# Attention's q/k and k/v loads: two 256 KB transfers of 2 KB runs each, in place of one 512 KB transfer of 4 KB runs

### What is the reference?

```python
# attention, blocks along the sequence, all float32
intra = (qb @ kb.T * Dmask) @ vb
inter = (qb * lam_pow) @ kv_state
out[:, :, sl] = intra + inter
kv_state = lam_block * kv_state + (kb * rev_pow).T @ vb
# dense MLP on x = attention's rows, (1536, 512)
h = np.maximum(x @ w_in, 0.0)          # 512 -> 2048
x = (h * h) @ w_out                    # 2048 -> 512
# experts: e_idx = argmax(x @ w_gate), gated rows
h = np.maximum(x[mask] @ w1[e], 0.0)   # 512 -> 1024
ye = h @ w2[e]
out[mask] = gate_w[mask, None] * eom[mask, e, None] * ye
```

### Which lines change?

Each load of `qk_t` becomes a load of q and a load of k, and each load of `kv_n` a load of k's rows and one of v's rows. Source and destination are the same bytes as before. A transfer has 128 runs of 2 KB, one for each partition, where it had 128 runs of 4 KB. Both halves count on the semaphore that the whole counted on, and the waits for a slot go from 16 to 32 for each filling.

```diff
             def load_qk(n):
-                sp.dma_start(qk_t[:, n % (U * B)], qk_cols[n]).then_inc(qk_in[n % (U * B)], 16)
+                for part in range(2):
+                    sp.dma_start(qk_t[:, n % (U * B), part], qk_cols[n][:, part]).then_inc(qk_in[n % (U * B)], 16)
 
             def load_kv(n):
-                sp.dma_start(kv_n[:, n % (U * B)], kv_rows[n]).then_inc(kv_in[n % (U * B)], 16)
+                for part in range(2):
+                    sp.dma_start(kv_n[:, n % (U * B), part], kv_rows[n][:, part]).then_inc(kv_in[n % (U * B)], 16)
...
-                        pool.wait_ge(qk_in[sl], 16 * (i + 1))
+                        pool.wait_ge(qk_in[sl], 32 * (i + 1))
...
-                        pool.wait_ge(kv_in[sl], 16 * (i + 1))
+                        pool.wait_ge(kv_in[sl], 32 * (i + 1))
...
-            act.dma_start(qk_t[:, 0], qk_cols[0]).then_inc(qk_in[0], 16)
+            for part in range(2):
+                act.dma_start(qk_t[:, 0, part], qk_cols[0][:, part]).then_inc(qk_in[0], 16)
...
-                pe.wait_ge(qk_in[sl], 16 * (i + 1))
+                pe.wait_ge(qk_in[sl], 32 * (i + 1))
...
-                    pe.wait_ge(kv_in[sl], 16 * (i + 1))
+                    pe.wait_ge(kv_in[sl], 32 * (i + 1))
```

### What does the profiler show before the change?

The page is one execution under the profiler, slowest core; times in us unless marked ns, Lnnn a source line. Parts: engine busy times, 40 slices in busy tenths (PEclk is TensorE's granted clock), DMA queues, the critical chain, the costliest instruction groups (busy, mean ns, idle before and its releaser), DMA issues.

```text
span 522.4 us, 8875 instructions
## 1 busy us (share of the span) xinstructions
PE 513.8 (98%) x2978; PEld 422.6 (81%) x2979; DVE 271.6 (52%) x452; ACT 201.7 (39%) x329; POOL 72.3 (14%) x80
## 2 busy tenths in 40 slices
PE   8999999999999999999999999999999999999995
PEld 7887888888878888887888887778888888888884
DVE  7677444443422222243557455745665757993222
ACT  3445444433322122243334353126271728762121
POOL 7860000000000000000000200321213122222000
PEclk9999999999999999999999999999999999999998
DMA  8983423221300000181232317252837474951000
GB/s 333 408 297 95 128 80 117 85 70 39 135 1 1 1 0 1 51 312 40 82 106 96 129 69 253 92 162 83 311 115 280 136 263 161 355 219 43 24 20 2
DMA packets 27220, 67.89 MB, mean 130 GB/s; under 512 B 3184, under 2 KB 3312, under 8 KB 27188
## 3 DMA queue, kind: packets, MB, share of 16 engines
q1 hardware_dynamic: 24404, 59.33, 32.5%
q0 software_dynamic: 2640, 7.61, 4.1%
q10 hardware_dynamic: 144, 0.52, 0.3%
HBM read 59.05 MB, written 9.44 MB: 131 GB/s over the span
## 4 chain that ended last, share of the span: by engine, by line
PE 95%; DMA 2%; DVE 1%; POOL 1%; issue 0%; POOLq 0%; ACT 0%; SPq 0%; DVEq 0%
PE bank L1162 25%; PE bank L1245 25%; PE bank L1321 17%; PE bank L1334 16%; PE bank L1136 5%; PE bank L1208 2%; PE bank L1147 2%; DMA qk_t<-in_qk_cols 2%; PE bank L1198 1%; PE bank L1220 1%; PE bank L1268 1%; POOL le_mat L430 0%; DVE scale_in L1072 0%; POOLq L68 0%; DVE y L982 0%
## 5 line engine op out<-in xcount | busy, mean ns | idle before, releaser
L1162 PE MATMUL bank<-x,win 128*128 128x512 f32 x576 | 139.5, 392 | 0.0
L1245 PE MATMUL bank<-wout,hsplit 128*128 128x512 f32 x576 | 137.4, 389 | 0.0
L1162 PEld LDWEIGHTS bank<-x,win 128*128 128x128 f32 x576 | 107.1, 188 | 23.9 <-issue 2.0
L1245 PEld LDWEIGHTS bank<-wout,hsplit 128*128 128x128 f32 x576 | 108.1, 188 | 22.4
L1334 PE MATMUL bank<-wexp,h2T 128*128 (+1 forms) x384 | 97.7, 401 | 0.0
L1321 PE MATMUL bank<-wexp,xsT 128*128 (+1 forms) x384 | 94.9, 395 | 0.1
L1321 PEld LDWEIGHTS bank<-wexp,xsT 128*128 128x128 f32 x384 | 70.6, 188 | 14.4 <-DVE xsT L915 0.5
L1334 PEld LDWEIGHTS bank<-wexp,h2T 128*128 128x128 f32 x384 | 69.4, 188 | 15.0 <-issue 2.4
L930 DVE TENSOR_TENSOR hsplit<-sq_h,hsplit 128x512 fp32r<-128x512 f32 x48 | 33.2, 692 | 78.7 <-ACT hsplit L632 78.5
L925 DVE TENSOR_TENSOR sq_h<-bank,relu_h 128x512 f32<-128x512 f32 x48 | 33.1, 690 | 58.7 <-ACT relu_h L623 58.7
L632 ACT CAST hsplit<-sq_h 128x512 fp32r<-128x512 f32 x48 | 29.8, 621 | 87.5 <-PE bank L1245 81.5
(11 more groups left out here) (182 smaller groups left out, 373.9 us busy)
## 6 DMA issues: line engine op xcount, KB each, us to landing
raw_e<-in_moe_w SPq DMA_DIRECT2D x64, 512.0 KB, 4.9
kv_n<-in_kv_rows SPq DMA_DIRECT2D x12, 512.0 KB, 7.3
qk_t<-in_qk_cols SPq DMA_DIRECT2D x11, 512.0 KB, 7.1
raw_in<-in_moe_w_in SPq DMA_DIRECT2D x16, 256.0 KB, 2.9
raw_out<-in_moe_w_out SPq DMA_DIRECT2D x16, 256.0 KB, 2.6
x_rows<-y_sb SPq DMA_DIRECT2D x12, 256.0 KB, 2.7
x_early<-y_sb SPq DMA_DIRECT2D x8, 256.0 KB, 2.9
qk_t<-in_qk_cols ACTq DMA_DIRECT2D x1, 512.0 KB, 3.5
```

The costliest lines, as they stand in the source:

```text
L1162: last = nc.tensor.matmul(bank[kt % 2][:, :], win[:, kt, a, j, :], x[:, blk, c, j, :], start=(j == 0 and (a, c) == THREE[0]), stop=(j == J ...
L1245: last = nc.tensor.matmul(bank[4 + r][:, :], hsplit[:, kt % 2, a, r * P:(r + 1) * P], wout[:, kt, c, :], start=(kt == 0 and (a, c) == THRE ...
```

### How long did it take before?

| what | value |
|---|---|
| time, median of 3 | 525.08 us (525.05 to 525.35) |
| the profiled execution's own time | 524.17 us |
| its span in the profile | 522.4 us |
| granted TensorE clock, mean | 0.997 |
| TensorE matmul busy | 513.8 us, 98% of the span |
| VectorE, ScalarE, GpSimd busy | 271.6, 201.7, 72.3 us |
| chain that ended last | PE 95%, DMA 2%, DVE 1%, POOL 1% |
| attention's loads | 12 of kv_n, 12 of qk_t (one by ScalarE), 512 KB each |
| median from issue to landing | kv_n 7.3 us, qk_t 7.1 us |

### Faster or slower?

The kernel needs nearly the same time, 0.31% more.

The changed kernel takes 526.70 us (median of 17, 526.15 to 527.79) against 525.07 us (median of 17, 524.15 to 527.18) for the kernel before. The ratio is 1.0031, 95% interval 1.0023 to 1.0039: slower by 1.2 to 2.0 us. The profiled execution took 526.15 us, its span is 524.4 us, its mean granted clock 0.999.

A forecast was written before the change was run, and what follows sets the result against it. The prediction took TensorE to carry the end nearly everywhere, with a load of attention on its path only at the first reload. That landing 0.65 us later, added to 525.08 us, gave about 525.7 us, range 524.8 to 527.2.

The forecast's parts named there:

- Where the path is: Unit 4's q and k, the first reload: the one load on TensorE's path, with TensorE idle only 0.39 us for it.
- Volume, not issue time, sets the landing: First reload: queued data ahead sets its landing; an issue 2 to 3 us later costs nothing, some 5 us still queued.
- The rate at 2 KB: Transfers ahead of the first reload: 2 KB packets 3 to 12% slower, likeliest 5%, so it lands 0.65 us later.
- another case, a rate 15% lower throughout: First reload: with 2 KB packets 15% slower, the landing alone is 2 us later and the time 527 us.
- Nothing is added after unit 4: Later units: 1 MB takes 2.7 us against TensorE's 3.2; v's rows land over 2 us ahead of use.
- The way to the other side: Unit 0's k and v and the reload land earlier, the 0.39 us idle goes: 524.6 us; no separate chance given.

### Why the prediction had the direction and the place right, and the size too small

Attention works through 12 units of 1 MB each, with buffers for four; the q and k of unit 4 are the first load that reuses a buffer (the first reload). A run is one contiguous piece of a transfer. The main cause of the loss is that loads in runs of 2 KB move fewer bytes in a microsecond than loads in runs of 4 KB, and that the loads of the first four units stand in the queue ahead of the first reload, whose landing sets TensorE's start on unit 4 and so the end. That reload landed at 17.30 us in place of 16.01 us. With only the first four units' loads split the kernel took 526.64 us, 1.0035 of the kernel before, the whole loss (1.0031); with only the reloads split it took 525.28 us, 1.0002. Nothing behind attention adds to it: in all eight traces the execution's time less the start of the MLP's first matmul is 482.3 to 482.9 us.

- Where the path is: the prediction took the first reload as the one place where a load bounds TensorE. Right: TensorE was idle for 0.39 us before it and is idle for 1.63 us now, and its start on that unit moved by 1.29 us.
- Volume, not issue time, sets the landing: right for the most part. With whole transfers of 2 KB runs the reload was issued at 7.62 us, as before the change, and still landed at 17.94 us; the kernel took 526.74 us. With 4 KB runs and seven tiny issues more, the reload was issued at 9.29 us and landed at 16.72 us; the kernel took 1.0012 of before (1.0001 to 1.0024). The prediction gave the later issue no cost; up to 0.24% is possible, of the 0.31% that the change cost.
- The rate at 2 KB: this is the term that was mis-sized. The prediction took one rate for the whole wait of some 13 us, 5% lower, and got 0.65 us. In the full queue that is what came, 388 GB/s in place of 408 between 10 and 30 us, 4.9% less. But from 2.5 to 8.5 us the loss is 18% (1.99 MB in place of 2.42 MB), which is 1.06 us alone. All three kernels that were traced with 2 KB runs in the first units' loads show 306 to 343 GB/s between 5 and 8.5 us; the four traces with whole loads of 4 KB runs there show 374 to 420. The exception is a kernel with 4 KB runs whose loads were split by even and odd partitions, with 329 GB/s, so something other than run length can slow this stretch too. The landing moved by 1.29 us, twice the 0.65 us of the sum, and the time by 1.63 us where 0.6 was forecast. The time is inside the range of 524.8 to 527.2 us, whose upper end came from another case, a rate 15% lower throughout. It is slower by over 0.2%, which had a chance of 0.35, and not within 0.2%, which had 0.60: had the first microseconds been given a rate of their own, the sum would have stood on the right side of that bound.
- Nothing is added after unit 4: right. With the reloads split the queue goes on at 386 to 388 GB/s, by which a unit's 1 MB takes 2.7 us against TensorE's 3.18 us, and that costs nothing measurable (1.0002, interval 0.9993 to 1.0010).
- The way to the other side, smaller transfers that overlap less and land earlier: it did not happen. GpSimd took unit 0's k and v at 8.00 us against 7.83 before, and the first reload landed 1.29 us later.
- A stall in TensorE's own instructions near 30 us, in the changed kernel's trace (0.88 us in all) and not in the first trace of the kernel before, is not shown to be part of the effect: a second trace of the kernel before, at 525.25 us, has it as well (0.61 us), and with only the reloads split the trace has the longer one, 0.51 us, while the median is that of before.

In the Trainium skill, "DMA: Bandwidth & Descriptors", section "Why small descriptors are slow (HBM only)" gives a fixed overhead of some 3 cycles for a packet on top of one cycle for each 32 bytes. By my estimate from it a byte costs 2.3% more at 2 KB than at 4 KB (134 cycles in place of 131 for 4 KB); the trace agrees in direction, with 4.9%. The same page of the Trainium skill, in its section "Specifications", states 512 B as the least transfer for line rate, by which 2 and 4 KB would be alike; here they are not, 388 against 408 GB/s, and the measurement decides.

What stays open: why the first 8.5 us suffer so much more than the rest. It goes with run length, since whole transfers of 2 KB runs show it as well (320 GB/s between 5 and 8.5 us). That SyncE's and ScalarE's queues run at once is not needed for it: in the changed kernel SyncE's queue has 1.20 MB between 5 and 8.5 us and ScalarE's next to nothing, and the rate is 343 GB/s. No run here separates the other causes. Open too is how the medians differ by 1.63 us where the landing differs by 1.29 us between the first traces, and by 0.84 us at the start of unit 4 from the second trace of before. One thing can add time in single executions: with whole loads of 2 KB runs a wait of 2.08 us was followed by a clock at half speed, which cost about 1.5 us in its next three groups of matmuls (4.09 us in place of 2.58), and with loads split by even and odd partitions a wait of 2.44 us was followed by the same. The traced execution of the changed kernel, its fastest, has none of that, and its slower ones were not traced. Their mean granted clocks are on record: the five of 17 with 0.995 or 0.996 took 527.3 us on average, and the twelve with 0.997 to 0.999 have a median of 526.6 us. So a lower clock goes with the slowest executions, but without them 1.5 of the 1.63 us are still there.

### What carries over to other kernels?

Look for the one load that the busy engine waits for, and count what stands ahead of it in the queue: a change of the transfers is worth what it does to the time which that volume takes, and later loads that arrive with slack hide it, as they did here. A loss of rate read from a full queue in the middle of a kernel need not hold for its first microseconds: with whole loads of 4 KB runs the rate from 2.5 to 8.5 us was 403 GB/s (396 in the second trace) beside 408 later, with 2 KB runs 331 beside 388. Take it from the stretch in which the load in question waits. Take medians for a difference of a third of a per cent (1.6 us): between two traces of the same kernel, a stall and a later landing made 1.08 us here.

### What did the hardware show beyond that?

- Halving the run from 4 to 2 KB cost 4.9% of the rate in a full queue (388 GB/s in place of 408 from 10 to 30 us) and 18% from 2.5 to 8.5 us, with the engines' share between 10 and 30 us as high as before (104.6% and 101.8%).
- The issue of a 512 KB load cost SyncE 0.33 to 0.43 us mostly with 128 runs of 4 KB, and 0.54 to 0.66 us with 256 runs of 2 KB.
- Loads split by even and odd partitions, 64 rows of 4 KB each, were slow for most of attention: 243 GB/s from 2.5 to 5 us in place of 406, 355 from 20 to 25 us in place of 405, an issue of about 0.6 us each, the first unit's q and k landed 3.4 us later than before.
- TensorE's granted clock fell to half (from 2.4 to 1.2 GHz) after an idle time of 2.44 us in one kernel (0.50 from 8.5 to 11.5 us) and of 2.08 us in another (0.50 from 20 to 23 us); after 1.63 us in the changed kernel it stayed at 1.00.
